# Moving the second batch's LayerNorm arithmetic from VectorE to ScalarE at the boundary between two MLP stages

### What does this kernel compute?

```python
def _moe_ref(x, w_in, w_spatial, b_spatial, w_out):
    ...
    gated = u * v_s
    return (gated @ w_out).astype(np.float32)

def _moe2_ref(x, g_ln, w_ch1, w_ch2):            # w_ch1 512 x 2048, w_ch2 2048 x 512
    mu = np.mean(x, axis=-1, keepdims=True)
    var = np.mean((x - mu) ** 2, axis=-1, keepdims=True)
    xn = (x - mu) / np.sqrt(var + 1e-06) * g_ln
    ch = np.maximum(xn @ w_ch1, 0.0) @ w_ch2
    return (x + ch).astype(np.float32)
```

### Which lines change?

For the second batch the normalisation leaves VectorE. VectorE computes `shift = -mean * rstd` in one small operation per half, and ScalarE computes `Identity(rstd * Y + shift)`, tile by tile: tiles 0 and 1 in the projection's loop, tile 2 after `copy_p1`, tiles 3 to 5 after the first pair's second `prepare`. The second square root moves from ahead of `copy_p1` to behind tile 2. VectorE's first two weight sums of pair 1 stand at their usual places also in the first pair. GpSimd splits the output weights of pair 0 (`w2`) ahead of its first-layer weights instead of behind them, and the load of pair 2 waits for these as well. The eight transposed units use the banks 2, 3, 4, 5, 0, 1, 4, 5, and the first output matmuls wait for 14 of the 16 copies, the fourth group for all.

```diff
--- before.py
+++ after.py
@@ -91,6 +91,7 @@
         sd = put("sd", [P, T], F32)
         rs = put("rs", [P, 3, T], F32)
         rstd = put("rstd", [P, T], F32)
+        shift = put("shift", [P, T], F32)
 
         base_w = cursor[0]
         w_raw = [put(f"w_raw{s}", [P, 1024], F32) for s in range(2)]
@@ -245,7 +246,7 @@
         PT_BANKS = (4, 5)
         HASH_BANK, TURNED = 7, slice(C, C + P)
         FIRST_BITS = 2 * QUAD
-        LAST_XN_BANKS = (0, 1, 2, 3, 4, 5, 0, 1)
+        LAST_XN_BANKS = (2, 3, 4, 5, 0, 1, 4, 5)
         LAST_O_BANK = 0
         T_SUM = {2: 1, 3: 0, 4: 2, 5: 3}
         T_BLOCK = {0: (0, 0), 1: (1, 0), 6: (1, 1)}
@@ -316,6 +317,7 @@
         u_mm, u_relu = sem("u_mm"), sem("u_relu")
         s_mm, g_add, g_mul, g_hi, g_lo = (sem(n) for n in ("s_mm", "g_add", "g_mul", "g_hi", "g_lo"))
         y_mm, y_copy, y_bn, y_mv = sem("y_mm"), sem("y_copy"), sem("y_bn"), sem("y_mv")
+        y_shift = sem("y_shift")
         y_var, y_sd, y_newton, y_norm = sem("y_var"), sem("y_sd"), sem("y_newton"), sem("y_norm")
         xn_tr, xn_copied = sem("xn_tr"), sem("xn_copied")
         out_mm = sem("out_mm")
@@ -488,6 +490,8 @@
             def reload_pair(g):
 
                 sp.wait_ge(w2_split, 2 * (g - 1))
+                if g == 2:
+                    sp.wait_ge(w1_lo, 4)
                 load_pair(g)
 
             load_head(0, 0)
@@ -687,11 +691,14 @@
                 split_piece(n)
             t_sums_12(0)
             t_sums_34(0)
+            pool.wait_ge(s_mm, 2 * KU * B)
+            w2(0, 0, 16)
             w1_low(0, 0)
-            pool.wait_ge(s_mm, 2 * KU * B)
+            w1_low(1, 1)
+            channel_pair(1, 1, 16)
             for b in range(B):
                 g0, l0 = NPR * b, NPR // 2 * b
-                with pool.Fori(0, NPR // 2 - 1) as j:
+                with pool.Fori(1 - b, NPR // 2 - 1) as j:
                     for s in range(2):
                         channel_pair(g0 + 2 * j + s, s, 16 * (l0 + j + 1))
                 channel_pair(g0 + NPR - 2, 0, 16 * (l0 + NPR // 2))
@@ -919,7 +926,9 @@
                     if q == 0:
                         pe.wait_ge(w2_split, 2 * g)
                         if first and b == 0:
-                            pe.wait_ge(xn_copied, 2 * KD * B)
+                            pe.wait_ge(xn_copied, 2 * KD * B - 2)
+                    if q == HC and first and b == 0:
+                        pe.wait_ge(xn_copied, 2 * KD * B)
                     if r == 0:
                         pe.wait_ge(h_lo, START + 4 * g - 3 + n)
                     if first and b > 0 and n < 2:
@@ -948,7 +957,7 @@
                     if u == 0:
                         pe.wait_ge(y_copy, T * B)
                     if u >= T:
-                        pe.wait_ge(xn_copied, 2 * KD + u - T + 1)
+                        pe.wait_ge(xn_copied, 2 * KD + u - 3)
                     xn_transposes(1, u, LAST_XN_BANKS[u])
 
             def channel_pair(b, g, s, beside):
@@ -1106,6 +1115,12 @@
                 act.wait_ge(y_var, 2 * b + c + 1)
                 nc.scalar.activation(sd[:, HC * c:HC * (c + 1)], var[:, HC * c:HC * (c + 1)], ACT.Sqrt).then_inc(y_sd, 1)
 
+            def normalise(b, t):
+
+                act.wait_ge(y_shift, t // HC + 1)
+                nc.scalar.activation(XN[:, t, :], Y[:, b, t, :], ACT.Identity, bias=shift[:, t:t + 1],
+                                     scale=rstd[:, t:t + 1]).then_inc(y_norm, 1)
+
             def xn(b, u, at):
 
                 c, k = u // KD, u % KD
@@ -1155,6 +1170,9 @@
                         w1_high(g + 1, 1 - s, i, loads)
 
                 copy_p1(g, s)
+                if xns:
+                    normalise(B - 1, HC - 1)
+                    y_sqrt(B - 1, 1)
                 prepare(0)
                 if operands:
                     operand_hi(b + 1, 0)
@@ -1162,6 +1180,9 @@
                 passed(act)
                 hidden_hi(s, 0, 0, C11s)
                 prepare(1)
+                if xns:
+                    for t in range(HC, T):
+                        normalise(B - 1, t)
                 if operands:
                     operand_hi(b + 1, 1)
                 if not xns:
@@ -1251,6 +1272,8 @@
                         operand_hi(0, j - 1)
                 for t in range(T):
                     y(b, t)
+                    if b == B - 1 and t > HC:
+                        normalise(b, t - HC - 1)
                     if b < B - 1 and 2 <= t < T - 1:
                         if t == HC:
                             y_sqrt(b, 0)
@@ -1264,7 +1287,8 @@
                             w1_high(0, 0, 3, 16)
                         elif t == HC:
                             y_sqrt(b, 0)
-                y_sqrt(b, 1)
+                if b < B - 1:
+                    y_sqrt(b, 1)
             for b in range(B):
                 channel(b)
 
@@ -1386,7 +1410,11 @@
                 statistics(Y[:, b, t, :], t, T * b + t, y_bn, y_mv)
 
             def y_inverse_root(b, c):
-                inverse_root(slice(HC * c, HC * (c + 1)), 8 * b + 4 * c, y_sd, 2 * b + c + 1, y_newton)
+                cols = slice(HC * c, HC * (c + 1))
+                inverse_root(cols, 8 * b + 4 * c, y_sd, 2 * b + c + 1, y_newton)
+                if b == B - 1:
+                    nc.vector.scalar_tensor_tensor(out=shift[:, cols], in0=mv[:, cols, 0], scalar=-1.0, in1=rstd[:, cols],
+                                                   op0=ALU.mult, op1=ALU.mult).then_inc(y_shift, 1)
 
             def y_normalise(b, c):
                 for t in range(HC * c, HC * (c + 1)):
@@ -1443,7 +1471,7 @@
             def channel_pair(b, g, s, loads, more=True, operands=False, xns=False, adds=False):
 
 
-                if more and not xns:
+                if more:
                     w1_sum_1(g + 1, 1 - s, loads)
                 if adds:
                     final_add(b - 1, 0)
@@ -1460,9 +1488,6 @@
                 hidden_low(g, s, 0, 0, 0, C11s)
                 if xns:
                     y_inverse_root(b + 1, 1)
-                    y_normalise(b + 1, 1)
-                    w1_sum_1(g + 1, 1 - s, loads)
-                    w1_sum_2(g + 1, 1 - s)
                 if more:
                     w1_sum_3(g + 1, 1 - s)
                     w1_sum_4(g + 1, 1 - s)
@@ -1571,7 +1596,8 @@
                     y_stats(b, t)
                 variance(slice(0, HC), T * b + HC, y_mv, y_var)
                 y_inverse_root(b, 0)
-                y_normalise(b, 0)
+                if b < B - 1:
+                    y_normalise(b, 0)
                 for t in range(HC, T):
                     if b < B - 1:
                         xt_low(b + 1, t - HC)
```

### Where does the old version spend its time?

How to read it: one execution, slowest core, us unless ns; L and a number is a source line. 1 busy time by engine, 2 the same in 40 slices (tenths; PEclk the granted TensorE clock), 3 DMA queues, 4 the chain that set the end, 5 groups by cost and what they waited for, 6 DMA issues and landing times.

```text
span 653.6 us, 11799 instructions
## 1 busy us (share of the span) xinstructions
PE 635.9 (97%) x3564; PEld 568.6 (87%) x3564; DVE 457.7 (70%) x877; ACT 321.4 (49%) x690; POOL 366.6 (56%) x343
## 2 busy tenths in 40 slices
PE   7999999999999999999999988999999799999997
PEld 3899998899889989998899977988998689889986
DVE  5989989999999828446455876655556987555534
ACT  2888888888889825113442435223224323232210
POOL 7666788999888426400010353855568757555620
PEclk9999999999999999999999989999999999999999
DMA  6868667576553215300000210321121051211002
GB/s 183 278 183 213 186 168 211 166 208 180 167 157 102 55 50 178 98 0 1 2 0 1 66 65 1 114 80 65 64 65 65 8 216 57 75 65 64 2 1 96
DMA packets 29694, 64.59 MB, mean 99 GB/s; under 512 B 4504, under 2 KB 14232, under 8 KB 29656
## 3 DMA queue, kind: packets, MB, share of 16 engines
q1 hardware_dynamic: 28152, 58.62, 29.7%
q0 software_dynamic: 1344, 5.51, 3.0%
q10 hardware_dynamic: 160, 0.00, 0.0%
HBM read 48.62 MB, written 4.67 MB: 82 GB/s over the span
## 4 chain that ended last, share of the span: by engine, by line
PE 90%; DVE 5%; issue 2%; ACT 1%; DVEq 0%; ACTq 0%
PE bank L709 19%; PE bank L711 19%; PE bank L710 19%; PE bank L760 10%; PE bank L774 5%; PE bank L728 5%; PE bank L776 5%; PE bank L729 5%; PE bank L735 1%; DVE BL L1403 1%; PE bank L901 1%; DVE PTl L1298 0%; DVE negated L1283 0%; DVE S L1430 0%; DVE var L1351 0%
## 5 line engine op out<-in xcount | busy, mean ns | idle before, releaser
L1283 DVE TENSOR_SCALAR_CACHE_REDUCE negated<-bank 128x768 bf16<-128x768 f32 x96 | 91.8, 956 | 18.4 <-PE bank L729 15.0
L1298 DVE SCALAR_TENSOR_TENSOR PTl<-bank,PTh 128x384 fp32r<-128x384 f32 x192 | 97.8, 551 | 3.1 <-ACT PTh L1052 1.9
L1052 ACT ACTIVATE PTh<-bank 128x384 fp32r<-128x384 f32 x192 | 85.4, 493 | 16.1 <-PE bank L760 14.5
L1057 ACT ACTIVATE Pe<-bank,neg_max 128x768 f32<-128x768 f32 x96 | 87.1, 908 | 11.6 <-DVE negated L1283 11.3
L760 PE MATMUL bank<-cst,Pe 128*128 128x128 f32 x576 | 83.5, 278 | 1.1 <-DVE PTl L1298 1.1
L709 PE MATMUL bank<-BH,W1H 128*128 128x384 f32 x224 | 77.2, 345 | 6.7 <-DVE U4s L1434 2.5
L709 PE MATMUL bank<-W2H,Hh 128*128 128x512 f32 x192 | 75.4, 393 | 2.3 <-issue 1.3
L760 PEld LDWEIGHTS bank<-cst,Pe 128*128 128x128 f32 x576 | 65.7, 140 | 12.5 <-DVE PTl L1298 2.7
L710 PE MATMUL bank<-BL,W1H 128*128 128x384 f32 x224 | 76.2, 340 | 0.0
L711 PE MATMUL bank<-BH,W1L 128*128 128x384 f32 x224 | 76.2, 340 | 0.0
L711 PE MATMUL bank<-W2H,Hl 128*128 128x512 f32 x192 | 75.4, 393 | 0.0
(11 more groups left out here) (156 smaller groups left out, 1464.0 us busy)
## 6 DMA issues: line engine op xcount, KB each, us to landing
w_pair<-w_ch SPq DMA_DIRECT2D x16, 1024.0 KB, 4.9
q_raw<-qqT SPq DMA_DIRECT2D x16, 384.0 KB, 3.3
k_raw<-kkT SPq DMA_DIRECT2D x16, 384.0 KB, 3.9
v_raw<-v SPq DMA_DIRECT2D x16, 192.0 KB, 2.8
Xun<-OT SPq DMA_DIRECT2D x32, 96.0 KB, 2.8
Rden<-rden_rows SPq DMA_DIRECT2D x16, 192.0 KB, 3.7
out<-Y SPq DMA_DIRECT2D x12, 256.0 KB, 2.0
qk_raw<-qqT SPq DMA_DIRECT2D x15, 192.0 KB, 3.2
```

Source lines behind the costliest of these rows:

```text
L1057: nc.scalar.activation(Pe[n % 2][:, :].rearrange("p (c n) -> p c n", c=2), bank[:, 2 * (n % 2):2 * (n % 2) + 2, 0:C], ACT.Exp, bias=neg_ma ...
L1283: nc.vector.tensor_scalar(halves(negated[:, :]), bank[:, 2 * (n % 2):2 * (n % 2) + 2, 0:C], -SCALE, NO_MATCH, ALU.mult, ALU.min, accum_out ...
L1298: nc.vector.scalar_tensor_tensor(out=PTl[m][part], in0=pt(n, j).rearrange("p (k q) -> p k q", k=HC), scalar=EVERY_KEY, in1=f32(PTh[m][part ...
```

### How long did it take before?

| | |
|---|---|
| time, median of 3 (range) | 655.47 us (654.57 to 655.48) |
| time of the profiled execution; its span | 655.41 us; 653.6 us |
| busy over the span: PE, DVE, ACT, POOL | 635.9 (97%), 457.7 (70%), 321.4 (49%), 366.6 (56%) us |
| PE busy of 10 us, 370 to 380, 380 to 390, 390 to 400, 400 to 410, 410 to 420 | 10.00, 7.84, 8.54, 8.74, 10.00 us |
| granted TensorE clock in the same five stretches | 1.00, 0.90, 0.93, 1.00, 1.00 |
| first product of the first channel pair starts on PE | 383.52 us |

### Faster or slower?

New time over old: 0.993, so faster.

The changed kernel took 650.66 us (median of 5, 650.01 to 652.19) against 655.47 us (654.57 to 657.60): a ratio of 0.993 with a 95% interval of 0.9909 to 0.995. The profiled execution took 650.66 us with a span of 648.8 us, against 655.41 and 653.6 us.

What follows compares the result with a forecast made beforehand. TensorE was taken as the bound, 97% busy, losing 6.8 us at the first channel pair's start. Gains of 3.8, 1.2 and 0.6 us less 0.4 us made 5.2 us: 650.3 us, range 648.9 to 653.2 us.

Steps and rivals of the forecast that it cites:

- The first step: First channel pair, ScalarE's order: copy before square root ends TensorE's 2.16 us stall and slow matmuls behind it; 3.8 us gained.
- The second step: VectorE's queue ahead of U4s: normalisation leaves, half the weight sums move to idle time; 1.2 of 1.46 us gained.
- The third step: Wait for the last two transpose copies before the first output matmul: fourteen copies suffice; 0.6 of 1.26 us gained.
- GpSimd's output-weight split costs nothing: The output-weight split moves into 5 idle GpSimd microseconds near 368 us, at no cost.
- took back 0.4 us: Pair 1: GpSimd's next splits follow ScalarE's late weight roundings, VectorE's first sum waits, C11s behind it; 0.4 us lost.
- The strongest way to the other side: ScalarE's fuller queue reaches the copies later, TensorE stands over 2 us, its clock falls: 657.0 us; slower given 0.05.

### Why was the prediction right in the time and wrong in two of its steps?

The forecast was 650.3 us with a range of 648.9 to 653.2 us, and 650.66 us were measured.

**The main cause of the measured gain is VectorE's queue, and the largest part of it is the normalisation that left that queue.** VectorE had to make the statistics, the normalisation and the weight sums of the next pair before the sums that free TensorE's PSUM banks. In the kernel before TensorE needed 18.13 us from the first product of the channel stage to its first output matmul, and 13.00 us in the changed kernel. With the normalisation alone moved to ScalarE it took 15.71 us (2.42 us less), and with the normalisation alone put back into the changed kernel 15.42 us (2.42 us more). On top of it come the wait for 14 instead of 16 copies (with 16 the stretch was 14.33 us, 1.33 us longer) and the order of square root and copy (undone, 13.86 us, 0.86 us longer).

In the whole time the parts help only together. Putting the normalisation back cost 4.0 us (654.61 against 650.66 us; 1.43 us of the difference between the two profiled executions is a later first score matmul, which no run ties to it). Moving it alone gained 1.0 us (654.63 against 655.64 us). Of the 2.42 us that it gained alone in the stretch, 0.87 us were waits, and about 1.55 us were matmuls at full clock that had run at half clock in the kernel before. The new place of VectorE's first two weight sums, ahead of the square-root chain, was not tried alone. Two traces allow an estimate: both have the normalisation on ScalarE and the square root ahead of the copy. With the weight sums in their old place the product behind U4s starts 9.72 us after the first product, and with them in their new place 9.03 us after it. GpSimd's split differs too, but with it in its old place alone the wait for U4s stayed at 0.58 us. So the sums' place is worth an estimated 0.7 us.

**The first step, 3.8 us for putting the copy of the first product ahead of the square root, was wrong as a cause.** The prediction took the 2.16 us wait and the slow matmuls behind it, about 1.6 us, as a loss of ScalarE's order that adds to the others. With that order alone changed, the kernel took 655.65 us, the same as before (ratio 1.0003, interval 0.9987 to 1.0018). The 2.16 us wait was gone, a wait of 1.11 us for C11s, VectorE's first sum of the pair, stood in its place, the wait for U4s, a later sum of VectorE, grew from 1.46 to 2.90 us, and the clock fell there instead. These three waits hung on the one chain on VectorE: the sum fitted because the change also shortened that chain. With the chain short, undoing the order costs 0.86 us of the stretch and not 3.8 us.

**The second step, 1.2 of the 1.46 us for which TensorE waits for U4s, was nearly right.** The wait was 0.55 us where 0.3 us had been left. Both parts of the step were needed: with the normalisation moved and the weight sums in their old place TensorE came there sooner and still waited 1.76 us.

**The third step, the wait of the first output matmul for ScalarE's last copies of transposed tiles, was sized at half.** It was counted at 0.6 us because the copies were thought to come late. The wait of 1.26 us went altogether, and the weaker condition is worth 1.33 us in the stretch. It does not hang on VectorE's queue: with the normalisation alone moved it stayed at 1.26 us. One term in this step was too small: a tile normalised on ScalarE took 0.82 us where it ran alone and 2.23 us for three, not about 0.6 us. That was harmless, since the tiles ran while ScalarE would have waited. No table load stands in ScalarE's records between the copies, the Identity tiles and the square root; the one ahead of the gated MLP's square root, 1.28 us near 246 us, remains. This agrees with the Trainium skill, "ScalarE: Activation LUTs", section "Table sets: the hidden batching unit", which says that the cheap functions (relu, copy, identity) are part of every set.

**"GpSimd's output-weight split costs nothing" was wrong in mechanism, small in size.** Moved to 367 to 372 us it ran beside VectorE, whose multiplication of 0.55 us took 1.64 us, and the second batch's statistics began at 379.03 instead of 376.23 us. With the split in its old place the stretch was 12.60 us, 0.4 us shorter, and the time 650.79 us, the same within its spread. The Trainium skill, "SBUF — State Buffer", section "Who interferes with whom", says that a VectorE instruction with two SBUF inputs contends with a GpSimd instruction that reads SBUF, and that the contended port pair is an exclusive lock. The trace agrees: the stretched multiplication has two such inputs, and the statistics, with one input, took 0.66 to 0.70 us in the traces before and after, also beside GpSimd. The prediction also took back 0.4 us, because GpSimd's next splits and VectorE's first sum would come late in the next pair. That loss did not show: TensorE has no wait between 391.5 and 410 us.

**The clock.** In the kernel before, the granted clock fell to 0.50, the lower of the two levels, after a wait of 2.16 us, and the prediction was right that this would go: it is 1.00 from 380 to 410 us. It fell instead at the start of batch 1, to 0.50 after a wait of 1.97 us, where the kernel before had waited 2.03 us at full clock. There 1.1 us are lost that the prediction did not have. That the total still fits is partly luck: the first score matmul came 0.88 us earlier in the profiled execution of the changed kernel. The change did not cause this, as kernels with all or nearly all of the change show both: it started at 10.55 and 10.56 us with the order of square root and copy undone and with the wait for 16 copies, and at 11.65 us with GpSimd's split in its old place.

**The strongest way to the other side did not happen.** ScalarE, with more work in its queue, was to reach the copies late, hold TensorE up for more than 2 us and so let the clock fall. ScalarE was busy for 9.16 of the 10 us from 390 to 400 us, but the copies did not hold TensorE up.

### What carries over to other kernels?

When one engine has several waits on the critical path within some microseconds, follow each back to see if one queue ends them all; if so, they do not add up, and removing the first only lengthens the next until that queue is shorter. Work taken off the queue that frees PSUM banks pays even where it runs slower on its new engine (three tiles in 2.23 instead of 1.46 us), if that engine would have waited. An idle slot of GpSimd is not free if VectorE runs operations at that time that GpSimd stretches: here multiplications and subtractions of two SBUF tensors, and in the kernel before also the normalisation of three tiles, 2.40 instead of 1.46 us.

### What did the runs show of the hardware?

- TensorE's clock fell after waits of 1.92, 1.97, 2.16 and 2.90 us, for some 3 us each, at a cost of about 1.6 us in slow matmuls, of which later waits took up 0.5 us at the start of batch 1. It did not fall after waits of 1.11, 1.15, 1.37 and 1.76 us. At the start of batch 1 all eight traces have the same wait of 1.96 to 2.03 us; the clock fell behind it in the changed kernel and in three of the other kernels (GpSimd's split in its old place, VectorE's normalisation put back, ScalarE's normalisation alone) and not in the other four. So a wait of 2 us makes a fall possible and not certain. The Trainium skill, "TensorE: Matmul & The Clock Gate", section "What's actually happening", says that the gate's window runs free and does not start with the kernel, which agrees with equal waits that end differently.
- The kernel before shows the same from one execution to the next. In 7 of its 36 executions beside the experiments the mean granted clock was 1.00, with a median of 654.4 us; in the other 29 it was 0.995 or 0.997, with a median of 655.7 us. So a difference of some 1.3 us goes with whether the clock falls.
- The first four matmuls on real data took 847 ns each (median) in the kernel before and 486 ns in the changed kernel, though code and data there are the same; behind them the first score matmul starts 0.88 us apart. The granted clock is shown as 1.00 in both, so what slowed them stays open. Of the six other traces three have the slow start and three the fast one.
- A normalisation of three tiles on VectorE took 1.46 us alone and 2.40 us beside GpSimd's split in the kernel before, though it reads only one large SBUF tensor (from the timelines of the two engines):

```profile
380.53 2.56 POOL L537 TENSOR_TENSOR W2L<-w_pair,W2H 128x512 fp32r<-128x512 f32 x2
...
381.89 2.40 DVE L1393 TENSOR_SCALAR XN<-Y,mv,rstd 128x512 f32<-128x512 f32 x3
```

- From the first score matmul to the first product of the channel stage TensorE took 372.11 us in the kernel before, 372.41 us with ScalarE's order alone changed, and 372.72 to 372.83 us in the changed kernel and the five others, which all have the new small tensor. In the changed kernel the extra time falls between attention and the second batch's spatial product, ahead of any changed instruction. One subtraction of VectorE beside GpSimd took 2.32 us there in the changed kernel, where it took 0.69 us before; but others were stretched as much in the kernel before (one took 2.34 us), so this alone explains nothing. That the new small tensor, which moves the later buffers, causes the extra time was not tried.
